# First expert inside the loop, TensorE branching per group of 16 products, edge loads of 64+3 rows, last output tiles released singly

**Profile.** How to read it: one execution, slowest core, us unless ns; L and a number is a source line. 1 busy time by engine, 2 the same in 40 slices (tenths; PEclk the granted TensorE clock), 3 DMA queues, 4 the chain that set the end, 5 groups by cost and what they waited for, 6 DMA issues and landing times.

```text
span 519.2 us, 10098 instructions
## 1 busy us (share of the span) xinstructions
PE 461.8 (89%) x3622; PEld 428.7 (83%) x3623; DVE 287.6 (55%) x675; ACT 213.2 (41%) x462; POOL 128.0 (25%) x121
## 2 busy tenths in 40 slices
PE   7685999888857879959999979999999999999993
PEld 7675888777847879959999978999999999999982
DVE  2757699688210101101010128998888888888881
ACT  2223443451311313313222326665666655756541
POOL 8333412512000000000000133333335222253202
PEclk9978899898996989979999999999999999999998
DMA  9954548932665769958878751231214122141001
GB/s 194 181 104 96 115 89 313 355 141 77 211 166 184 229 189 294 288 184 269 273 263 246 209 103 63 81 80 42 82 41 143 43 78 63 60 139 43 0 1 61
DMA packets 71795, 75.17 MB, mean 145 GB/s; under 512 B 32712, under 2 KB 47432, under 8 KB 71752
## 3 DMA queue, kind: packets, MB, share of 16 engines
q1 hardware_dynamic: 70024, 69.85, 47.9%
q0 software_dynamic: 1728, 4.72, 2.4%
HBM read 65.12 MB, written 9.44 MB: 144 GB/s over the span
## 4 chain that ended last, share of the span: by engine, by line
PE 69%; DMA 9%; DVE 6%; SPq 6%; issue 6%; ACT 2%; POOL 0%; POOLq 0%; ACTq 0%; DVEq 0%
PE ps L995 66%; DMA x_by_expert<-x_sb 5%; SPq L364 4%; SPq L348 2%; DMA qk_tok<-in_k 2%; DMA raw<-in_moe_w_in 2%; PE ps L1212 1%; DMA xg<-x_by_expert 1%; DMA x_by_expert<-x_sb,xslot 1%; PE ps L1008 0%; DVE mx L789 0%; DVE pr L793 0%; DVE gL L919 0%; PE ps L1068 0%; DVE sm L799 0%
## 5 line engine op out<-in xcount | busy, mean ns | idle before, releaser
L995 PE MATMUL ps<-xe,raw 128*128 128x128 f32 (+2 forms) x512 | 77.2, 317 | 21.0 <-issue 20.8
L995 PEld LDWEIGHTS ps<-xe,raw 128*128 128x128 f32 x512 | 75.7, 208 | 22.2 <-issue 22.1
L523 POOL TENSOR_TENSOR wiL<-raw,wiH 128x512 fp32r<-128x512 f32 x48 | 61.9, 1291 | 123.8 <-DVE mg L972 111.4
L995 PE MATMUL ps<-hid,raw 128*128 128x128 f32 (+2 forms) x512 | 70.8, 297 | 0.0
L919 DVE TENSOR_TENSOR woL<-wo_in,woH 128x1024 f32 (+1 forms) x8 | 9.8, 1226 | 109.6 <-ACT woH L565 109.6
L995 PEld LDWEIGHTS ps<-hid,raw 128*128 128x128 f32 x512 | 69.0, 191 | 0.0
L995 PE MATMUL ps<-x2H,wiH 128*128 128x384 f32 x192 | 64.9, 338 | 2.7 <-DVE x2L L919 2.7
L995 PE MATMUL ps<-x2H,wiL 128*128 128x384 f32 x192 | 64.6, 336 | 0.0
L995 PE MATMUL ps<-x2L,wiH 128*128 128x384 f32 x192 | 64.4, 336 | 0.0
L995 PE MATMUL ps<-woH,gH 128*128 (+1 forms) x144 | 56.8, 394 | 2.2 <-DVE gL L919 2.2
L995 PE MATMUL ps<-woL,gH 128*128 (+1 forms) x144 | 56.6, 393 | 0.0
(11 more groups left out here) (127 smaller groups left out, 757.5 us busy)
## 6 DMA issues: line engine op xcount, KB each, us to landing
raw<-in_moe_w SPq DMA_DIRECT2D x32, 1024.0 KB, 7.6
raw<-in_moe_w_in SPq DMA_DIRECT2D x24, 512.0 KB, 3.6
x_by_expert<-x_sb SPq DMA_DIRECT2D x1, 4608.0 KB, 23.8
xg<-x_by_expert SPq DMA_DIRECT2D x8, 512.0 KB, 3.6
wo_in<-in_moe_w_out SPq DMA_DIRECT2D x8, 512.0 KB, 7.1
v<-in_v SPq DMA_DIRECT2D x4, 576.0 KB
qk_tok<-in_q SPq DMA_DIRECT2D x8, 256.0 KB, 5.6
qk_tok<-in_k SPq DMA_DIRECT2D x8, 256.0 KB, 5.0
```

The lines of the kernel that those rows point to most:

```text
L523: nc.gpsimd.tensor_tensor(wiL[:, r, :, :], raw_wi_tile(r), wiH[:, r, :, :].bitcast(F32), ALU.subtract).then_inc(s_wil, 1)
L995: return T.matmul(out_, a, b, start=start, stop=stop, skip_group_check=True)
```

**Timings so far.**

| what | before |
|---|---|
| median of three runs | 523.13 us (518.1 to 523.88) |
| the profiled execution | 521.05 us, span 519.2 us |
| TensorE busy | 461.8 us (89%), 3622 products |
| VectorE, ScalarE, GpSimd busy | 287.6, 213.2, 128.0 us |
| mean granted TensorE clock | 0.957 |
| instruction reads in the span | 30 of 0.49 MB and 13 of 0.11 MB in all |
| expert stage | about 134 to 308 us |
| feed-forward stage | about 309 us to the end |

**Computes.**

```python
def _moe_ref(x, w_gate, w1, w2, capacity):   # w1 (8,512,1024), w2 (8,1024,512), capacity 288
    expert_idx = np.argmax(x @ w_gate, axis=1)
    ...
    h = np.maximum(np.einsum('ecd,edf->ecf', disp, w1), 0.0)
    y = np.einsum('ecf,efd->ecd', h, w2)
    ...
    out[i] = gate_w[i] * y[expert_idx[i], pos[i]]

def _moe2_ref(x, w_in, w_out):               # w_in (512,2048), w_out (2048,512)
    h = x @ w_in
    sp = np.where(h > 20.0, h, np.log1p(np.exp(np.minimum(h, 20.0))))
    g = h * np.tanh(sp)
    return g @ w_out
```

**Change tried.** The loads of v at the four edges are split into 64 and 3 rows. TensorE branches on the count around each half of the hidden products and each half of the result products, 16 products a group. All engines run expert 0 in the loop over experts 0 to 6. The wait on the zeroed result tiles, the wait ahead of the feed-forward stage and the release of the three last output tiles are split, one of the three being copied by VectorE. GpSimd's token lists are scattered between the first low parts of the feed-forward stage and no longer during the experts.

```diff
-                sp.dma_start(vwin[lo - r0:hi - r0, g, :].rearrange("p (h d) -> p h d", h=H),
-                             v[b, :, lo:hi, :].rearrange("h s d -> s h d")).then_inc(s_vw[b], 16)
+                for a, z in [(lo, hi)] if hi - lo == WIN else [(lo, lo + BLK), (lo + BLK, hi)]:
+                    sp.dma_start(vwin[a - r0:z - r0, g, :].rearrange("p (h d) -> p h d", h=H),
+                                 v[b, :, a:z, :].rearrange("h s d -> s h d")).then_inc(s_vw[b], 16)
...
@@ GpSimd
-            for t in range(NT):
-                pool.wait_ge(s_h, M1 * min(t, E - 1) + M1 // 2 + t // E)
+            def list_tokens(t):
                 pool.indirect_dma_start(tok_dram, bass.IndirectOffsetOnAxis(ap=slot[:, t:t + 1], axis=0),
                                         toku[:, t:t + 1], None).then_inc(s_tsc, 16)
...
+            for i in range(MF):
+                lows(0, i // 4, i % 4)
+                if i < NT:
+                    list_tokens(i)
...
@@ ScalarE
-            expert(0, True, False)
-            with act.Fori(1, E - 1) as e:
-                expert(e, False, False)
-            expert(E - 1, False, True)
+            act.wait_ge(s_yz, 1)
+            with act.Fori(0, E - 1) as e:
+                expert(e, False)
+            expert(E - 1, True)
...
-            out_copy(SWEEP - 1)
+            act.wait_ge(s_out, 16 * SWEEP * (SWEEP - 1))
+            for t in (0, 2):
+                act.wait_ge(s_lt, t + 1)
+                copy(ob[:, t, :], ps[:, out_bank(SWEEP - 1, t), :]).then_inc(s_lob[t], 1)
...
@@ VectorE
+                    if static and i - 2 == SWEEP * MF - 1:
+                        for t in range(SWEEP):
+                            toks_ = slice(t * P, (t + 1) * P)
+                            dve.wait_ge(s_gh, i - 1)
+                            low(gL[:, r2 % 2, toks_], ps[:, 3 + r2, toks_], gH[:, r2 % 2, toks_], s_lgl)
...
@@ TensorE
-            def expert(e, first, last):
-
-                def body(w):
+            def expert(e, last):
+
+                count = tokens_of(pe, e)
+                for half in range(2):
+                    by_width(pe, count, lambda w: hidden(e, half, w))
+                for half in range(2):
+                    by_width(pe, count, lambda w: result(e, half, w))
+                    if half == 0 and not last:
+                        pe.wait_ge(s_hr, (e + 1) * M1)
+                        transpose_x(e + 1)
...
-            def result(e, first, last_, w):
-
-                if not first:
-                    pe.wait_ge(s_yc, e * M2)
-                for c in range(M1):
+            def result(e, half, w):
+
+                if half == 0:
+                    pe.wait_ge(s_yc, (e + 1) * M2)
+                for c in range(half * (M1 // 2), (half + 1) * (M1 // 2)):
...
-            expert(0, True, False)
-            with pe.Fori(1, E - 1) as e:
-                expert(e, False, False)
-            expert(E - 1, False, True)
+            with pe.Fori(0, E - 1) as e:
+                expert(e, False)
+            expert(E - 1, True)
...
@@ ff1
+                    if static and i == 0:
+                        pe.wait_ge(s_yc, M2 * E + c + 1)
...
@@ emit2
+                    if final:
+                        pe.wait_ge(s_lgl, t + 1)
...
+                    if final:
+                        last.then_inc(s_lt, 1)
...
-            pe.wait_ge(s_yc, M2 * E)
             pe.wait_ge(s_wol, E)
```

More of the change, by code:

```diff
@@ L233, in build @@
         s_e, s_out = sem("mish_residual"), sem("out_stored")
+        s_lgl = sem("last_g_low")
+        s_lt = sem("last_tiles_done")
+        s_lob = [sem(f"last_tile_copied{t}") for t in range(SWEEP)]
         block = ctx.enter_context(nc.Block())
@@ L513, in _ @@
                                         None).then_inc(s_scat, 16)
-            pool.wait_ge(s_slot, 1)
-            for t in range(NT):
-                pool.wait_ge(s_h, M1 * min(t, E - 1) + M1 // 2 + t // E)
+            def list_tokens(t):
                 pool.indirect_dma_start(tok_dram, bass.IndirectOffsetOnAxis(ap=slot[:, t:t + 1], axis=0),
@@ L539, in scatter_out @@
                 for t in range(SWEEP):
-                    pool.wait_ge(s_ob, SWEEP * sweep + t + 1)
+                    if sweep < SWEEP - 1:
+                        pool.wait_ge(s_ob, SWEEP * sweep + t + 1)
+                    else:
+                        pool.wait_ge(s_lob[t], 1)
                     pool.indirect_dma_start(out, bass.IndirectOffsetOnAxis(
@@ L546, in _ @@
                 wi_low(r, r)
-            for sweep in range(SWEEP):
+            pool.wait_ge(s_slot, 1)
+            for i in range(MF):
+                lows(0, i // 4, i % 4)
+                if i < NT:
+                    list_tokens(i)
+            for sweep in range(1, SWEEP):
                 for r in range(4):
                     lows(sweep, 0, r)
-                if sweep:
-                    scatter_out(sweep - 1)
+                scatter_out(sweep - 1)
                 hi = MF // 4 if sweep < SWEEP - 1 else MF // 4 - 1
@@ L668, in body @@
                             xe_copy(e + 1, c)
-                    if first:
-                        act.wait_ge(s_yz, 2)
                     for m in range(M2):
@@ L922, in _ @@
             V.tensor_copy(x2H[:, :, :], nothing).then_inc(s_yz, 1)
-            V.tensor_copy(x2L[:, :, :], nothing).then_inc(s_yz, 1)
+            V.tensor_copy(x2L[:, :, :], nothing).then_inc(s_yc, M2)
             def expert(e):
@@ L934, in expert @@
                 by_width(dve, tokens_of(dve, e), body)
-            expert(0)
-            with dve.Fori(1, E) as e:
+            with dve.Fori(0, E) as e:
                 expert(e)
@@ L958, in mish @@
                 if third:
-                    dve.wait_ge(s_gh, i - 1)
-                    low(gL[:, r2 % 2, :], ps[:, 3 + r2, 0:SW], gH[:, r2 % 2, :], s_gl)
+                    if static and i - 2 == SWEEP * MF - 1:
[3 more added lines that the diff above has]
+                            low(gL[:, r2 % 2, toks_], ps[:, 3 + r2, toks_], gH[:, r2 % 2, toks_], s_lgl)
+                    else:
+                        dve.wait_ge(s_gh, i - 1)
+                        low(gL[:, r2 % 2, :], ps[:, 3 + r2, 0:SW], gH[:, r2 % 2, :], s_gl)
                 if second:
@@ L987, in _ @@
                 mish(SWEEP * MF + r, r)
+            dve.wait_ge(s_out, 16 * SWEEP * (SWEEP - 1))
+            dve.wait_ge(s_lt, 2)
+            V.tensor_copy(ob[:, 1, :], ps[:, out_bank(SWEEP - 1, 1), :]).then_inc(s_lob[1], 1)
         @block.tensor
@@ L1096, in attend @@
                     if t == 0:
-                        pe.wait_ge(s_vw[0], 16 * BPB)
+                        pe.wait_ge(s_vw[0], 16 * (BPB + 2))
                     if t == NT // 2:
-                        pe.wait_ge(s_vw[1], 16 * BPB)
+                        pe.wait_ge(s_vw[1], 16 * (BPB + 2))
                     if t in (0, NT // 2):
@@ L1222, in transpose_rest, with expert, hidden @@
                 pe.wait_ge(s_x3c, e + 1)
-            def expert(e, first, last):
-                def body(w):
+            def expert(e, last):
+                count = tokens_of(pe, e)
[6 more added lines that the diff above has]
+                        transpose_x(e + 1)
+            def hidden(e, half, w):
+                if half == 0:
                     if w > FULL:
@@ L1230, in body @@
                         pe.sem_inc(s_xt3, 1)
[L1231 to L1238, removed]
+                pe.wait_ge(s_raw[half], 16 * (e + 1))
+                for m in range(half * (M1 // 2), (half + 1) * (M1 // 2)):
                     if m >= 4:
@@ L1242, in hidden @@
                         if m == 0:
-                            pe.wait_ge(s_xe, K1 * e + (c + 1 if first else K1))
-                        elif first and c == 0 and m < 4:
-                            pe.wait_ge(s_xe, K1 * e + m + 1)
+                            pe.wait_ge(s_xe, K1 * e + c + 1)
                         last = mm(ps[:, m % 4, 0:w], w1_tile(c, m), xe[:, c, 0:w], c == 0, c == K1 - 1)
                     last.then_inc(s_h, 1)
-            def result(e, first, last_, w):
-                if not first:
-                    pe.wait_ge(s_yc, e * M2)
-                for c in range(M1):
+            def result(e, half, w):
+                if half == 0:
+                    pe.wait_ge(s_yc, (e + 1) * M2)
+                for c in range(half * (M1 // 2), (half + 1) * (M1 // 2)):
                     pe.wait_ge(s_hr, e * M1 + c + 1)
                     if c % (M1 // 2) == 0:
-                        pe.wait_ge(s_raw[2 + c // (M1 // 2)], 16 * (e + 1))
+                        pe.wait_ge(s_raw[2 + half], 16 * (e + 1))
                     for m in range(M2):
@@ L1260, in result @@
                             last.then_inc(s_y, 1)
[L1261 to L1265, removed]
+                if half == 0:
+                    last.then_inc(s_w2u, 1)
             keep_warm(3, WARM_SCATTER)
@@ L1298, in ff_step, with emit2 @@
```

(14 more changed lines are left out.)

**Effect.** The edit saved 6.1% of the run time.

The changed kernel takes 489.39 us (488.88 to 489.68, four runs) against 521.5 us (518.1 to 523.88, four runs): a ratio of 0.9388, with a 95% interval of 0.9327 to 0.9449. The kernel before varies more than the changed one: over all its launches on record, those beside the experiments included, it took 513.0 to 525.5 us, and its profiled launch, 521.05 us, lies near its median.

The account below looks back on a forecast made before the run. The prediction started from TensorE, busy 89% of the span and standing still between experts for code fetches. Its terms summed as 523 - 12 + 2 - 4 - 1.5 - 0.5 = 507 us, with a range of 495 to 526 us.

Parts of the forecast that it names:

- 4 us for the edge loads: Loads of v: splitting 67 rows into 64+3 removes most of a 13.38 us queue stand and about 4 us of TensorE's key-tile wait.
- 12 us for the standstills: Expert stage: about 12 of the 20.5 us that TensorE stands still between experts go, some fetches moving into the first expert.
- 2 us of cost for the added branches: Expert stage: three further branches per expert give back about 2 us of the gain.
- the two reasons given for the gain in the expert stage: All experts but the last in one loop, so its first pass touches nearly all code; groups of 16 products shorten jumps.
- The holes are reads of code: Between experts: TensorE's standstills of 9.31, 5.27 and 5.94 us, 20.5 us in all, are fetches of code not yet run.
- a width not used before: Between experts: one of three reasons given for code fetches; experts that repeat a width were said to show no such hole.
- Tail and finer wait, 1.5 and 0.5 us: Single release of the last output tiles saves about 1.5 us; the finer wait ahead of the feed-forward stage 0.5 us.
- The strongest counter-case: Expert stage: 24 added jumps each miss fetched code, 60 us more against 20 saved, about 555 us; slower by over 1%: 0.17.

Follow-up runs that it names:

- run 192: Not a follow-up run: the words say that expert 5 is the first to run products of 192 tokens, in the kernel before.

**Why the prediction was wrong: direction right, half the gain missing.**

The change made the kernel 32.1 us faster, 521.5 to 489.4 us, where I had summed up 16 us. The step that failed is the sum: it had no term for TensorE's slower clock behind each standstill (7 us), 4 us for the edge loads (6 to 9 us measured), 12 us for the standstills (15 us) and 2 us of cost for the added branches (none seen); and of the two reasons given for the gain in the expert stage one was worth nothing. The main cause of the measured gain is TensorE's branching in groups of 16 products. With one branch around the whole expert put back in the changed kernel, the time was 502.4 us with expert 0 in the loop and 503.9 us with expert 0 in its own copy; with groups it was 489.4 and 488.9 us. That is 13 to 15 us. (By the ratios to the kernel before, launched beside each, 0.9705 and 0.9753 against 0.9388 and 0.9431, it is 14 to 19 us.) The second cause is the four edge loads of v: with 67 rows in one transfer again the time was 498.7 us, 9.3 us more. Counts of products below are rows of the trace, which lists each product of the experts twice.

**The holes are reads of code: right.** I took the standstills of 9.31, 5.27 and 5.94 us between experts for TensorE reading instructions. Each of these holes has two or three 16 KB instruction reads in it, and between them, from 165 to 283 us, there is none. One branch around the whole expert put back in the changed kernel, and nothing else, brought back holes of 4.89, 3.49 and 3.24 us, each with such a read in it. In the changed kernel five blocks are read around expert 0 and none during six experts after it.

The Trainium skill, "Runtime: NRT & Kernel Launch", section "Instruction fetch mechanics", says that instructions come in blocks of 16 KiB by sequential reads ahead, into 128 KiB for TensorE, first in first out, and that a taken branch stalls when its target isn't in a window of two pages. The reads of 16 KB and the stalls behind long jumps agree with it; the window of two does not, since the changed kernel's loop, which took five reads around its first pass, ran six more passes (116 us) with none. With one branch around the whole expert put back in the changed kernel there was a hole of 3.24 us before expert 6, where the width before it is repeated. That would fit a block pushed out by a later one, but no run isolates it.

**How much of the holes would go: somewhat low.** I said 12 of 20.5 us. The holes went from 20.8 us (with a fourth of 0.24) to 5.8 us, 15 us gained.

**Why they would go: half wrong.** I gave two reasons, that all experts but the last share a loop and that jumps get shorter. The first brings nothing beside the second: 488.9 us with expert 0 in a copy of its own. In that kernel the first pass through the loop reads four more blocks, and only 0.20 us of hole shows behind the turn; the reads are hidden behind the products, I take it because the code passed over between two groups is short; no run varies that length by itself. My sentences that a hole goes with "a width not used before", and that experts which repeat a width show none, fail too. In the kernel before, experts 0, 2 and 4 run products of 128 tokens, and expert 4 had a hole of 5.94 us though expert 2 had run the same code. Expert 5 is the first to run 192 tokens, and before it stands next to nothing:

```profile
244.75 0.24 issue
244.99 15.86 PE ps L995 x96
```

The hole before expert 4 did not come back when expert 0's own copy and the one branch around the whole expert were both put back in the changed kernel, and its cause is open.

**Three further branches per expert cost 2 us: wrong.** No such cost shows. The changed kernel has unbroken runs of products from 149.33 to 216.68 us, TensorE is busy throughout its windows there (15.07 of 15.07 us), and 128 products across experts 5 and 6 took 20.80 us before the change and after it.

**The clock behind the holes: missing from the sum, and the largest error.** I counted only the standstill. Behind the old holes the granted clock was at the lower of its two levels: 38 products in the first 8 us after the 9.31 us hole, 62 in the next 8. The first 96 products of experts 1, 2 and 4 took 16.04, 12.39 and 13.88 us; after the change, 13.30 us, and for the other two 10.7 us each (a row of 128 products, 15.07 us, less the 4.35 us of its first 32). That is 2.7, 1.7 and 3.2 us, 7.6 us in all, of which expert 0's own slower run takes back some 0.6. The test by itself: TensorE made to wait 5.7 us before seven experts, with no code added to be read, cost 56.1 us where the stops alone make 36.4 us. So each stop cost a further 2.8 us in slower products behind it. What followed shorter holes differed, and not by their length: in the changed kernel the hole of 3.62 us left the clock at 1.00; with the 67-row loads back, a hole of 3.50 us was followed by 96 products in 14.79 instead of 13.30 us; with expert 0 in its own copy, one of 2.76 us by 64 products in 10.63 instead of 8.7 us (by 4.35 us for 32). The Trainium skill, "TensorE: Matmul & The Clock Gate", section "What's actually happening", says that half speed is the default state and activity lifts it; the rows agree.

**The edge loads, 4 us: too low.** I took the 13.38 us during which the queue of loads stood to be caused by the 67-row transfer, and expected most of it and 4 of TensorE's 5.3 us wait for a key tile to go. The cause is right: with 67 rows put back alone, a v load took 12.98 us to issue and the wait was 4.6 us; with the loads split, the longest issue is 4.02 us and the wait is gone. The wait belongs to an earlier stand of the queue than the 13.38 us (which began at 53.37 us, when the tile had landed): the load of q behind the first edge loads stood 8.04 us and kept the key tile back. From 43 to 47.5 us the kernel before moved 18 GB/s, the changed one 160. These are the windows, before and then after (length; busy time of TensorE, weight load, VectorE, ScalarE and GpSimd; clock, share of busy transfer engines, GB/s):

```profile
43.00:47.50 4.50, 3.66 (x78) 2.89 (x76) 4.19 (x9) 2.12 (x4) 1.82 (x3) 1.00 0.08 18
47.50:52.00 4.50, 0.00 (x0) 0.03 (x1) 1.94 (x5) 0.27 (x1) 2.48 (x4) 0.58 0.93 196
```

```profile
43.00:47.50 4.50, 4.50 (x93) 4.10 (x90) 4.22 (x9) 2.20 (x4) 1.58 (x2) 1.00 0.90 160
47.50:52.00 4.50, 3.44 (x78) 2.78 (x76) 4.28 (x9) 2.18 (x4) 4.22 (x6) 1.00 0.97 159
```

A share of 0.08 is little more than one transfer engine of 16. The Trainium skill, "DMA: Bandwidth & Descriptors", section "Why a DMA increments its semaphore by 16 and not by 1", says that a transfer is spread over the largest number of engines up to 16 that divides the slowest dimension of both its sides; by that rule 67 rows get one engine and 64 rows sixteen, which the trace supports. The wait also cost clock: 0.58 while TensorE stood, and 0.50 in the 3 us of products from 52 us on. I counted 4 us of the one wait and neither this clock nor what else the standing queue held up. Measured: 6.1 us between the two traces at the first expert product; with 67 rows put back alone, 7.8 us there and 9.3 us in the whole time.

**Tail and finer wait, 1.5 and 0.5 us: the first right, the second too low.** The tail gained 1.2 us in the last stage and about 0.3 us just ahead of it. From the end of the last expert's hidden products to the first feed-forward product it was 11.34 us (297.31 to 308.65) and now is 9.64 us (269.23 to 278.87), 1.7 us less. The two traces show these differences; no run isolates either part. In that stretch the kernel before was waiting for a weight load to land (8.74 us in its chain), and after the change that load no longer stands in the chain.

**The sum by spans.** 6.1 us ahead of the experts, 15 us of holes, 7 us of clock, 1.7 us at the turn to the feed-forward stage and 1.5 us at the end make 31.3 us, which is 519.2 less 487.9. The runs that put back groups (13 to 15 us) and edge loads (9.3 us) cover 22 to 24 of the 32 us, and the tail and the finer wait add about 3. Some 5 to 7 us are assigned to a part by no run. The old hole before expert 4 with its slow products (9 us) is the likeliest place for them, but by the ratios to the kernel before (14 to 19 us for the groups, 9.5 to 11.7 for the edge loads) little or nothing is left over.

**The strongest counter-case**, that each added jump misses the code held and the kernel ends at 555 us (its own terms, 523 and 60 less 20, make 563), was refuted by the absence of any 16 KB instruction read from 149.4 to 266 us.

**What to carry to other kernels.**

Where an engine chooses between compiled variants inside a loop, try keeping what each branch jumps over short; here four groups of 16 products in place of one branch around 64 gave 13 to 15 us of 502, and the reads of code that remained ran mostly behind products. When a standstill of TensorE is removed, read the granted clock of the stretch behind it and add what comes back: 2.8 us for each stop of 5.7 us here. Before blaming the number of small pieces for a slow queue of loads, look at the share of busy transfer engines: a load of 67 rows ran at 18 GB/s, and split into 64 and 3 it did not hold up the ones behind.

**What I had not expected of the hardware.**

- TensorE ran the loop of experts, with the three widths that occur in it, without any 16 KB instruction read for six experts (116 us), after five reads around the first.
- Code of the same width was read again in some kernels: 5.94 us before expert 4 in the kernel before, and 3.24 us before expert 6 with one branch per expert.
- Holes of much the same length differed in what followed: after 3.62 us the clock stayed at 1.00, after 3.50 us the next 96 products took 1.5 us longer, and after 2.76 us the next 64 took 1.9 us longer.
